# Routing a mixture of experts block by block inside the feed-forward loop

## The edit

Routing is done per block of three token tiles, during the next block, in six parts on VectorE after chunks 6, 8, 10, 11, 12 and 13; TensorE ranks after chunk 9 and places the ids after chunk 14. Since the experts' counts aren't known yet, each expert has a fixed range of 18 columns of 128 slots (144 columns); a running count per expert (`next_e`) stands in for the base offsets. The ids of all blocks are added in one PSUM bank that is first filled with zeros. Only ids (two terms) go through the matmuls. The gate isn't computed before sorting: each row of x2 in DRAM gets its 8 logits less the top one behind its 512 numbers (rows of 520), the gather brings them, ScalarE takes the exponentials and VectorE the inverse of their sum, per expert tile. After the last block the x2 copies and transposed copies are spread over ScalarE and VectorE and three banks, and the last block's six parts run in a row. A table `tile_col` maps tiles to columns; the first gather needs only `id_g`. Constants are made in block 0. The store of the last rows is issued behind all of expert 0's weights, and expert 1's weights wait for the first gather. TensorE waits for the second half of an expert's weights only ahead of its second layer.

```diff
+COLS_E = TOK_TILES
+COLS = E * COLS_E
+ROW = DM + E
+ROUTE_AT = (6, 8, 10, 11, 12, 13)
...
-                for n in (1, 2):
+                for n in (1, 2, 4, 6):
                     load(n)
-                store_x2(BLOCKS - 1)
-                for n in (4, 6):
-                    load(n)
+                sp.wait_ge(acc_out, TT * (BLOCKS - 1) + 1)
+                store_x2(BLOCKS - 1, 0)
+                sp.wait_ge(acc_out_dve, 1)
+                store_x2(BLOCKS - 1, 1)
+                sp.wait_ge(acc_out, TT * (BLOCKS - 1) + 2)
+                store_x2(BLOCKS - 1, 2)
+                store_below(BLOCKS - 1)
+                sp.wait_ge(xg_in, 16)
...
+            def route(j, part):
...
+                if part == 0:
+                    dve.wait_ge(logits_done, TT * (j + 1))
+                    dve.wait_ge(route_const, 1)
+                    then(1, dve.tensor_reduce(top[:, :], ps_logits, AX_X, ALU.max))
+                    then(2, dve.tensor_tensor(onehot[:, :, :], ps_logits, per_tile(top[:, :]), ALU.is_equal))
+                    dve.wait_ge(below_free, j + 1)
+                    dve.tensor_tensor(below[:, :, :], ps_logits, per_tile(top[:, :]), ALU.subtract)\
+                        .then_inc(below_done, 1)
+                if part == 1:
+                    then(3, dve.tensor_tensor(onehot[:, :, :], onehot[:, :, :],
+                                              iota_e[:, :].unsqueeze(1).broadcast_to([P, TT, E]), ALU.mult))
+                    then(4, dve.tensor_reduce(first[:, :], onehot[:, :, :], AX_X, ALU.max))
+                    dve.tensor_tensor(onehot_b[:, :, :], onehot[:, :, :], per_tile(first[:, :]), ALU.is_equal)\
+                        .then_inc(oh_ready, 1)
+                if part == 2:
+                    dve.wait_ge(ranked, j + 1)
+                    then(5, dve.tensor_tensor(pos[:, :, :], ps_rank[:, 0:TT * E].rearrange("p (t e) -> p t e", e=E),
+                                              next_e[:, :].unsqueeze(1).broadcast_to([P, TT, E]), ALU.add))
+                    dve.tensor_tensor(next_e[:, :], next_e[:, :], ps_rank[:, TT * E:(TT + 1) * E], ALU.add)\
+                        .then_inc(rank_out, 1)
+                    then(6, dve.tensor_tensor(pos[:, :, :], pos[:, :, :], onehot_b[:, :, :], ALU.mult))
+                    then(7, dve.tensor_reduce(slot[:, :], pos[:, :, :], AX_X, ALU.add))
+                if part == 3:
+                    then(8, dve.tensor_copy(slot_i[:, :], slot[:, :]))
+                    then(9, dve.tensor_scalar(slot_a[:, :], slot_i[:, :], 7, None, ALU.logical_shift_right))
+                    then(10, dve.tensor_scalar(slot_b[:, :], slot_i[:, :], P - 1, None, ALU.bitwise_and))
+                if part == 4:
+                    then(11, dve.tensor_tensor(is_a[:, :, :], iota_b[:, :].unsqueeze(1).broadcast_to([P, TT, COLS]),
+                                               slot_a[:, :].unsqueeze(2).broadcast_to([P, TT, COLS]), ALU.is_equal))
+                    dve.tensor_tensor(is_b[:, :, :], iota_b[:, 0:P].unsqueeze(1).broadcast_to([P, TT, P]),
+                                      slot_b[:, :].unsqueeze(2).broadcast_to([P, TT, P]), ALU.is_equal)\
+                        .then_inc(cols_ready, 1)
+                if part == 5:
+                    wide = [P, TT, COLS]
+                    dve.tensor_tensor(cols[:, :, 0, :], is_a[:, :, :], iota_p[:, 0:1].unsqueeze(2).broadcast_to(wide),
+                                      ALU.mult).then_inc(cols_ready, 1)
+                    dve.tensor_tensor(cols[:, :, 1, :], is_a[:, :, :], tile_no[:, :].unsqueeze(2).broadcast_to(wide),
+                                      ALU.mult).then_inc(cols_ready, 1)
+                    dve.wait_ge(cols_ready, 3 * (j + 1))
+                    then(12, dve.tensor_scalar(tile_no[:, :], tile_no[:, :], float(TT), None, ALU.add))
...
-            for n in range(2, PIECES_E):
+            for n in range(PIECES_E):
                 split_e(0, 0, n)
...
+            def gate_of(g):
+                dve.wait_ge(share_done, g + 1)
+                dve.tensor_reduce(den[:, :], shares[:, :], AX_X, ALU.add).then_inc(share_read, 1)
+                dve.wait_ge(share_read, g + 1)
+                dve.tensor_scalar(den[:, :], den[:, :], 1e-9, None, ALU.add).then_inc(gate_step, 1)
+                dve.wait_ge(gate_step, 2 * g + 1)
+                dve.reciprocal(gate_s[:, bass.ds(g, 1)], den[:, :]).then_inc(gate_step, 1)
+                dve.wait_ge(gate_step, 2 * g + 2)
...
+            def rank_block(j):
+                pe.wait_ge(oh_ready, j + 1)
+                pe.matmul(ps_rank[:, 0:TT * E], before[:, :], onehot_b[:, :, :].rearrange("p t e -> p (t e)"),
+                          start=True, stop=False, skip_group_check=True)
+                for t in range(TT):
+                    rest = TT - t
+                    ins = pe.matmul(ps_rank[:, (t + 1) * E:(TT + 1) * E].rearrange("p (t e) -> p t e", e=E),
+                                    ones_b[:, :], onehot_b[:, t, :].unsqueeze(1).broadcast_to([P, rest, E]),
+                                    start=False, stop=t == TT - 1, skip_group_check=True)
+                ins.then_inc(ranked, 1)
+
+            def place_ids(j, last):
+                pe.wait_ge(cols_ready, 3 * (j + 1))
+                for t in range(TT):
+                    ins = pe.matmul(ps_id, is_b[:, t, :], cols[:, t, :, :].rearrange("p c n -> p (c n)"),
+                                    start=False, stop=last and t == TT - 1, skip_group_check=True)
+                ins.then_inc(ids_done, 1)
...
+                        if f == ROUTE_AT[1] + 1:
+                            rank_block(j - 1)
+                        if f == ROUTE_AT[5] + 1:
+                            place_ids(j - 1, False)
```

More of the change, by code:

```diff
@@ L188, in build @@
+        gone = place("gone", [P, COLS], F32)
+        reached = place("reached", [P, ID_TILES, E - 1], F32)
+        shift_to = place("shift_to", [P, ID_TILES], F32)
         assert at[0] <= after_xT
         place, at = region(after_xT)
[L190 to L204, removed]
+        before = place("before", [P, P], BF16)
@@ new lines, in build @@
+        ones_b = place("ones_b", [P, P], BF16)
+        iota_b = place("iota_b", [P, COLS], I32)
+        iota_g = place("iota_g", [P, ID_TILES], F32)
+        iota_e = place("iota_e", [P, E], F32)
+        iota_p = place("iota_p", [P, 1], F32)
+        ones_f = place("ones_f", [P, E], F32)
+        start_e = place("start_e", [P, E], F32)
+        next_e = place("next_e", [P, E], F32)
+        tile_no = place("tile_no", [P, TT], F32)
+        top = place("top", [P, TT], F32)
+        first = place("first", [P, TT], F32)
@@ new lines, in build @@
+        below = place("below", [P, TT, E], F32)
+        onehot = place("onehot", [P, TT, E], F32)
+        onehot_b = place("onehot_b", [P, TT, E], BF16)
+        pos = place("pos", [P, TT, E], F32)
+        slot = place("slot", [P, TT], F32)
+        slot_i = place("slot_i", [P, TT], I32)
+        slot_a = place("slot_a", [P, TT], I32)
+        slot_b = place("slot_b", [P, TT], I32)
+        is_a = place("is_a", [P, TT, COLS], BF16)
+        is_b = place("is_b", [P, TT, P], BF16)
+        cols = place("cols", [P, TT, 2, COLS], BF16)
@@ L207, in build @@
         tiles_f = place("tiles_f", [P, E], F32)
+        spare = place("spare", [P, E], F32)
         upto_f = place("upto_f", [P, E], F32)
         base_f = place("base_f", [P, E], F32)
-        ones_f = place("ones_f", [P, E], F32)
+        n_tiles = place("n_tiles", [P, E], I32)
+        first_tile = place("first_tile", [P, E + 1], I32)
+        tile_col = place("tile_col", [P, ID_TILES], I32)
+        idx_g = place("idx_g", [P, 1], I32)
+        idx_s = place("idx_s", [P, 1], I32)
+        gate_s = place("gate_s", [P, MAX_TILES + TOK_TILES + 1], F32)
+        shares = place("shares", [P, E], F32)
+        den = place("den", [P, 1], F32)
         assert at[0] <= tmp, (at[0], tmp)
@@ L589, in cut_g, with route_consts @@
                     .then_inc(glo_done, 1)
+            def route_consts(f):
+                if f == 11:
+                    pool.wait_ge(split_lo, PIECES_FF)
+                    pool.iota(iota_b[:, :], pattern=[[1, COLS]], base=0, channel_multiplier=0)
+                    pool.iota(iota_e[:, :], pattern=[[-1, E]], base=E, channel_multiplier=0,
+                              allow_small_or_imprecise_dtypes=True)
+                    pool.memset(ones_f[:, :], 1.0)
+                if f == 12:
+                    pool.iota(iota_p[:, :], pattern=[[0, 1]], base=0, channel_multiplier=1,
+                              allow_small_or_imprecise_dtypes=True)
+                    pool.iota(tile_no[:, :], pattern=[[1, TT]], base=1, channel_multiplier=0,
+                              allow_small_or_imprecise_dtypes=True)
+                    pool.iota(iota_g[:, :], pattern=[[1, ID_TILES]], base=0, channel_multiplier=0,
+                              allow_small_or_imprecise_dtypes=True)
```

(100 more changed lines are left out.)

181 lines of the change are left out of this document (88 added, 93 removed).

## What the kernel has to compute

```python
x = attention(q, k, v)                 # (2304, 512), a banded and a downsampled part
h = x @ w_in                           # 512 -> 2048
x2 = (h * np.cos(h)) @ w_out           # 2048 -> 512
logits = x2 @ w_gate                   # 512 -> 8
expert_idx = np.argmax(logits, axis=1)
probs = softmax(logits)
gate_w = probs[np.arange(N), expert_idx]
for e in range(8):
    mask = expert_idx == e
    out[mask] = gate_w[mask, None] * (np.maximum(x2[mask] @ w1[e], 0.0) @ w2[e])
```

## Where the time went without the edit

| what | value |
|---|---|
| median of 3 runs | 904.93 us (902.0 to 907.16) |
| the profiled execution's span | 900.3 us |
| TensorE matmul busy | 827.4 us (92%) |
| VectorE busy | 541.0 us (60%) |
| ScalarE busy | 400.3 us (44%) |
| GpSimd busy | 332.2 us (37%) |
| 150 to 560 us (blocks): TensorE busy | 409.25 of 410 us |
| 572 to 615 us (routing): TensorE busy | 13.73 of 43 us, granted clock 0.57 |
| 615 to 900 us (experts): TensorE busy | 276.55 of 285 us |

### Profiler output for the unedited kernel

The page is one execution under the profiler, slowest core; times in us unless marked ns, Lnnn a source line. Parts: engine busy times, 40 slices in busy tenths (PEclk is TensorE's granted clock), DMA queues, the critical chain, the costliest instruction groups (busy, mean ns, idle before and its releaser), DMA issues.

```text
span 900.3 us, 16373 instructions
## 1 busy us (share of the span) xinstructions
PE 827.4 (92%) x5833; PEld 711.2 (79%) x5834; DVE 541.0 (60%) x835; ACT 400.3 (44%) x686; POOL 332.2 (37%) x440
## 2 busy tenths in 40 slices
PE   5788779999999999999999999617999999999996
PEld 4666668889999999998898998515888888888884
DVE  3989886875575576566566556394462544625621
ACT  4767765544334344343433433234352553525521
POOL 6988994343243333333334324111211212212121
PEclk9978997999999999999999999857999999999998
DMA  9999960200000000000000300325542625426110
GB/s 202 211 207 209 180 137 25 71 24 36 1 2 6 30 1 1 35 0 0 35 0 0 129 1 1 129 88 182 186 165 90 223 87 185 168 84 224 38 44 32
DMA packets 89025, 78.03 MB, mean 87 GB/s; under 512 B 64014, under 2 KB 68622, under 8 KB 88976
## 3 DMA queue, kind: packets, MB, share of 16 engines
q1 hardware_dynamic: 80784, 57.67, 24.0%
q0 software_dynamic: 3680, 11.02, 3.6%
q10 hardware_dynamic: 4512, 8.68, 3.1%
HBM read 67.91 MB, written 10.49 MB: 87 GB/s over the span
## 4 chain that ended last, share of the span: by engine, by line
PE 81%; DVE 12%; ACT 3%; DMA 1%; issue 1%; POOL 1%; POOLq 0%; SPq 0%; DVEq 0%; ACTq 0%
PE psum L1271 22%; PE psum L1358 14%; PE psum L1375 14%; PE psum L1256 7%; PE psum L1258 7%; PE psum L1257 7%; PE psum L1367 2%; PE psum L1286 2%; DVE probs L885 1%; PE psum L1346 1%; DVE max_l L882 1%; DVE sum_l L889 1%; ACT probs L678 1%; PE psum L1280 1%; DVE probs_d L899 1%
## 5 line engine op out<-in xcount | busy, mean ns | idle before, releaser
L1271 PE MATMUL psum<-w_out,g_hi 128*128 128x512 f32 x576 | 181.3, 395 | 2.0 <-POOL g_lo L588 2.0
L586 POOL TENSOR_SCALAR g_hi<-turns 128x384 fp32r<-128x384 f32 x96 | 53.8, 560 | 267.4 <-DVE turns L957 264.9
L747 ACT ACTIVATE angle<-angle 128x384 f32<-128x384 f32 x96 | 50.5, 526 | 220.7 <-DVE angle L952 220.7
L1256 PE MATMUL psum<-x_hi,w_in 128*128 128x384 f32 x384 | 132.9, 346 | 1.5 <-DVE turns L957 1.5
L1258 PE MATMUL psum<-x_hi,w_in 128*128 128x384 f32 x384 | 130.4, 340 | 0.0
L1257 PE MATMUL psum<-x_lo,w_in 128*128 (+1 forms) x384 | 129.0, 336 | 0.0
L1271 PEld LDWEIGHTS psum<-w_out,g_hi 128*128 128x128 f32 x576 | 107.1, 188 | 20.6 <-POOL g_lo L588 2.9
L957 DVE TENSOR_TENSOR turns<-angle,psum 128x384 f32<-128x384 f32 x96 | 53.2, 555 | 110.0 <-ACT angle L749 109.5
L1358 PE MATMUL psum<-w,xg_hi 128*128 128x512 f32 x352 | 113.7, 404 | 1.4 <-DVE xg_lo L1087 1.4
L1375 PE MATMUL psum<-w,hT_hi 128*128 128x512 f32 x352 | 114.0, 405 | 0.0
L1271 PE MATMUL psum<-w_out,g_lo 128*128 128x512 f32 x288 | 113.7, 395 | 0.0
(11 more groups left out here) (155 smaller groups left out, 1326.1 us busy)
## 6 DMA issues: line engine op xcount, KB each, us to landing
raw_e<-in_moe_w_dram SPq DMA_DIRECT2D x64, 512.0 KB, 5.2
q_nat<-in_q_dram SPq DMA_DIRECT2D x32, 144.0 KB, 4.6
v_grp<-in_v_dram SPq DMA_DIRECT2D x16, 288.0 KB
x_rows<-x SPq DMA_DIRECT2D x18, 256.0 KB, 2.1
v_win<-in_v_dram SPq DMA_DIRECT2D x64, 70.0 KB
k_nat<-in_k_dram SPq DMA_DIRECT2D x30, 144.0 KB, 5.2
raw<-in_moe_w_in_dram ACTq DMA_DIRECT2D x8, 512.0 KB, 5.7
raw<-in_moe_w_out_dram ACTq DMA_DIRECT2D x8, 512.0 KB, 3.4
```

The costliest lines, as they stand in the source:

```text
L586: pool.tensor_scalar(g_hi[r][:, :], turns[r][:, :], 1.0, 1.0, ALU.mult, ALU.mult).then_inc(ghi_done, 1)
L747: act.activation(angle[r][:, :], angle[r][:, :], ACT.Abs).then_inc(act_step, 1)
L1256: pe.matmul(ps_h[r][:, 0:BT], w_in[:, 0, k, cut], hi, start=k == 0, stop=False)
L1271: ins = pe.matmul(ps_acc[t][:, :], g[r][:, cut], w_out[:, f, a, :], start=f == 0 and g is g_hi and a == 0, stop=f == FC - 1 and g is g_lo)
```

## Forecast, written ahead of the run

It took TensorE, never idle, to bound the feed-forward blocks, with VectorE's chain 0.16 us short of it, and routing to bound the transition. 904.9 less 14, plus 8 for the blocks, gave 898.0 us, range 889 to 909.

## On the chip

The edit cost 1.5% of the run time.

The changed kernel takes 917.34 us (median of 4 runs, 914.54 to 919.76) against 905.42 us for the kernel before (4 runs): the ratio is 1.0146, 95% interval 1.0111 to 1.0182, so it is slower by about 13 us, where 898 us was forecast.

What follows compares the result with a forecast made beforehand.

Steps and rivals of the forecast that it cites:

- The transition: Between the blocks and the first expert matmul: shorter serial routing brings that matmul near 600 instead of 614.4, 14 us saved.
- TensorE's added matmuls: Routing work on TensorE inside five feed-forward blocks: about 0.65 us each, 3 us in all.
- VectorE's parts: Routing on VectorE inside five blocks: about 5.5 us each, partly absorbed, counted as 1 us of stall per block, 5 us.
- the wait for the ranks: In each block the third routing part waits on VectorE for ranks, as the x2T copy waits now (1.59 us).
- the holding beside GpSimd: In the blocks, VectorE products of two SBUF tiles fall beside GpSimd's g_lo and take 1.26 instead of 0.68 us.
- TensorE's being 1.6 us behind: In the blocks TensorE works about 1.6 us behind, so part of VectorE's added time is absorbed.
- The expert loop: After the first expert matmul: small gate steps are added off TensorE's path, at a cost of 0.
- The way in which it would end slower: Parts four and five held by GpSimd, late chunks stalling TensorE: 3 us stall, 0.65 work per block, 18 us; slower 0.20.
- The sum: Whole kernel: 904.9 - 14 + 8, given as about 898 us.

## Looking back

### Why the prediction was wrong

Forecast was 898 us, measured 917.3. The main cause of the outcome: routing inside the five feed-forward blocks made them 24.3 us longer (379.8 instead of 355.55), more than the 15.2 us by which the transition to the experts got shorter. VectorE's chain, which feeds TensorE, has almost no slack there, and the added parts lengthened it. With the same routing moved from behind each chunk's product, one chunk later, to the 1.24 us in which VectorE waits for the cosine, a block took 71.7 us instead of 76.1, and the kernel 890.7 us, 1.5% faster than before instead of 1.5% slower.

- **The transition, forecast as 14 us saved: right.** Measured 15.2. Its form was right too: the splits of expert 0's weights set the start, 25.9 us behind the last copy; with four of them put behind the first tile's rows it was 21.3.
- **TensorE's added matmuls, forecast as 0.65 us a block: right.** With all of them in place and only the parts of routing moved, a block cost 71.74 us against 71.14.
- **VectorE's parts, forecast as 1 us of stall a block: the step that failed.** It was 4.3 (4.9 less 0.6). In the trace TensorE was idle for 16.0 us more over the five blocks, 3.2 a block, and its matmuls were busy for 8.3 us more, 6 of them gone again when the parts were moved and TensorE no longer stopped. The prediction named both causes, the wait for the ranks and the holding beside GpSimd, and then let TensorE's being 1.6 us behind absorb most of it. But such a lag is a store that is used once and has to be filled again. Filling goes at 0.16 us a chunk (4.20 of TensorE against 4.04 of VectorE's chain), and in chunk 0 of a block another 0.8 was won back (4.50 instead of 5.27). Five chunks got 5.8 us longer and 0.9 came back, so little was absorbed, not most. Moving only the last three parts into the wait for the cosine took a block from 76.1 to 72.5; moving parts three to six a chunk later, so that the ranks were ready for the third, took it to 74.45.
- **The holding beside GpSimd was under-priced.** While GpSimd makes g_lo (the low part of the cosine's product), VectorE can be held. The prediction noted this for products with two SBUF inputs. It also met the instruction behind a part: the scaling of turns, harmless where it stood, was pushed into g_lo's time and took 1.17 us instead of 0.36, and a step on three numbers took 0.87 instead of 0.17. Without g_lo both were short again, and the five blocks cost 10.6 us over the kernel before without g_lo, instead of 24.3. Part of that fall may be that VectorE's chain also gets shorter by itself (3.25 us a chunk), which the runs don't part.
- **The expert loop, forecast as 0: wrong by 2.4 us.** In an expert's first tile VectorE has 9.8 us of splits and 2.8 us of other work in 12.46 us; three gate steps of 0.15 us and their waits came on top, its last splits ran into the next tile, and TensorE waited seven times, 0.3 us on average and 0.5 at most, for the low part of the hidden activations (hT_lo). With the gate steps moved the waits were gone; with ScalarE's exponentials moved alone they weren't.
- **The way in which it would end slower** (late parts held by GpSimd, each late chunk stalling TensorE by 3 us a block in all) was the right mechanism, priced at 18 us against the 14 gained, for 909 us; the blocks and the expert loop took 26.7 us. TensorE's idle time was near these 3 us a block; what was missing is that its matmuls were busy for 1.7 us more a block, not 0.65, and the 2.4 us of the expert loop.
- **The sum.** Its terms, 904.9 - 14 + 8, make 898.9, not 898.

### What to carry to other kernels

Work moved into a loop that looks idle has to be put where its engine waits, not merely on an engine that is 60% busy: the same six parts cost 4.9 us a block behind the product and 0.6 ahead of it. Before counting on slack, compare the period of the bounding engine with the shortest period of the chain that feeds it; the difference per turn, here 0.16 us, is what can be won back (and what the feeder waits at the loop's edge, 0.8 us a block here), and parts in successive turns have nothing to win back in. Look also at which instruction the added work pushes into a neighbour's time.

### What the runs showed of the hardware

- Beside GpSimd's subtraction of two SBUF tiles (about 1.0 us) a VectorE instruction that reads SBUF can wait until it ends, however small: 0.87 us for 3 numbers a partition, 0.17 without; 1.17 against 0.36 us for a scaling with one SBUF input. GpSimd gets longer too: 1.19 to 1.25 us instead of 1.01. GpSimd's instruction with one input also lengthens some: 0.91 us instead of 0.60 for a bf16 product of 432 numbers, also with g_lo gone. And VectorE holds GpSimd: with VectorE's splits of weights (two SBUF inputs, two in 3.41 us) started 0.5 us before it, a g_lo took 1.84 us instead of 0.99.
- The stretch up to block 0's last product, in which all these kernels do nearly the same work, took 212.6 to 219.5 us in the profiled executions. It accounts for part of the spread of a kernel's times, and small differences were therefore read from stretches of the trace. TensorE's waits for k_nat (the keys, loaded by DMA), 2.1 to 7.5 us of it, don't follow its length: they were 6.5 us in the shortest. The granted clock does: 0.95 in the shortest (TensorE's matmuls busy for 175.2 us), 0.90 in the two longest (187.1 and 187.7 us). Why the clock varied was not tried.
